# A second buffer for layer 2's activated values, another order in the drain, and two sums moved in round 1

## The diff under test

Layer 2's activated values get a second buffer in the memory of `w_raw[0]`. `signed_h2_ready` and `g2_ready` count halves of a pair, and each half of the maxima waits for its own half of the signed copy. In the drain VectorE takes the maxima of a pair before the difference of the pair before, and the last pair is rounded, subtracted and multiplied by halves. ScalarE rounds x2 (in the last tile behind the signed copy), VectorE only subtracts; in round 1 it does so before layer 1's difference. The two sums of round 1 move from steps 7 and 11 to steps 2 and 4, their gating by VectorE to steps 4 and 6.

```diff
-    signed_h2, g2 = (mem["w_raw"][2][:, 2 * T * n:...] for n in range(2))
+    signed_h2, g2_even, g2_odd = (mem["w_raw"][k][:, at:at + 2 * T]...
+                                  for k, at in ((2, 0), (2, 2 * T), (0, 0)))
+    g2 = [g2_even, g2_odd]
...
+    def in_drain(l2):
+        return isinstance(l2, int) and PAIRS * (NT - 1) - 1 <= l2 < PAIRS * NT
...
+    def late_halves(i, s, later):
+        if not isinstance(i, int) or not 1 <= i <= STATIC:
+            return []
+        return [ROUND_0 + 2 * (i - 1) + n for n in range(2) if ((2, 4) if i == 1 else (7, 11))[n] == s - later]
...
     # TensorE
-                if s in (7, 11) and late_half(i, s // 4 - 1) is not None:
-                    sum_half(pe, late_half(i, s // 4 - 1))
+                for m in late_halves(i, s, 0):
+                    sum_half(pe, m)
...
-                if k >= 2:
+                if 2 <= k <= PAIRS:
                     second(last + k - 2)
+            second_product(1, PAIRS - 1, last_lo_ready).then_inc(g2_used, 1)   # waits for each half
...
     # ScalarE
+        def split_x2(i):
+            act.wait_ge(g1_used, PAIRS * i)
+            wait(act, h2_ready, PAIRS * (i - 1))
+            nc.scalar.copy(x_hi[1][:], acc[0][:, :T]).then_inc(x2_hi_ready, 1)
+
+        def split_g2(l2, at):
+            if isinstance(l2, int) and l2 == PAIRS * NT - 1:
+                for c in range(2):
+                    act.wait_ge(g2_ready, 2 * l2 + c + 1)
+                    wait(act, g2_used, l2 - 1)
+                    nc.scalar.copy(g_hi[1][:, at, c], g2[at][:, c]).then_inc(last_hi_ready, 1)
+            else:
+                act.wait_ge(g2_ready, 2 * l2 + 2)
+                wait(act, g2_used, l2 - 1)
+                nc.scalar.copy(g_hi[1][:, at], g2[at]).then_inc(g2_hi_ready, 1)
...
+                    if s == 1 and (not isinstance(i, int) or 1 <= i < NT):
+                        split_x2(i)
                     if within(l2):
                         ...
-                        last.then_inc(signed_h2_ready, 1)
+                            nc.scalar.activation(signed_h2[:, c], ...).then_inc(signed_h2_ready, 1)
+                    if s == 1 and isinstance(i, int) and i == NT:
+                        split_x2(i)
...
     # VectorE
-            nc.vector.tensor_copy(x_hi[1][:], acc[0][:, :T]).then_inc(x2_hi_ready, 1)
...
+        def activate_g2(l2, pair):
+            wait(dve, g2_lo_ready, l2 - 1)
+            for c in range(2):
+                at = 2 * pair + c
+                dve.wait_ge(signed_h2_ready, 2 * l2 + c + 1)
+                nc.vector.scalar_tensor_tensor(out=g2[pair % 2][:, c], in0=signed_h2[:, c], ...
+                                               op0=ALU.mult, op1=ALU.max).then_inc(g2_ready, 1)
+
+        def split_g2(l2, at):
+            # the last pair by halves, the others whole: g_lo = g2 - g_hi
...
                 if s % 2 == 0:
                     if within(l2):
-                        dve.wait_ge(signed_h2_ready, l2 + 1)
-                        wait(dve, g2_lo_ready, l2)
+                        activate_g2(l2, (s - 4) // 2 % PAIRS)
+                    if in_drain(l2_pair(i, s - 3)):
+                        split_g2(l2_pair(i, s - 3), (s - 6) // 2 % 2)
...
-                    if s in (8, 12) and late_half(i, s // 4 - 2) is not None:
-                        gate_half(dve, late_half(i, s // 4 - 2))
+                    for m in late_halves(i, s, 2 if isinstance(i, int) and i == 1 else 1):
+                        gate_half(dve, m)
...
                 else:
-                    if within(l2):
+                    if within(l2) and not in_drain(l2):
+                        split_g2(l2, (s - 5) // 2 % 2)
+                    if isinstance(i, int) and i == 1 and s == 1:
+                        split_x2(i)
```

More of the change, by code:

```diff
@@ L64, in feed_forward @@
     alpha_sb, sign_sb = mem["alpha_sb"], mem["sign_sb"]
-    signed_h2, g2 = (mem["w_raw"][2][:, 2 * T * n:2 * T * (n + 1)].rearrange("p (c t) -> p c t", c=2) for n in range(2))
+    signed_h2, g2_even, g2_odd = (mem["w_raw"][k][:, at:at + 2 * T].rearrange("p (c t) -> p c t", c=2)
+                                  for k, at in ((2, 0), (2, 2 * T), (0, 0)))
+    g2 = [g2_even, g2_odd]
     x_hi, x_lo = [mem[f"x{k}_hi"] for k in (1, 2)], [mem[f"x{k}_lo"] for k in (1, 2)]
@@ L82, in feed_forward @@
     g1_ready = sem("g1_ready")
+    last_hi_ready, last_lo_ready = sem("last_hi_ready"), sem("last_lo_ready")
     g1_hi_ready, g1_lo_ready = sem("g1_hi_ready"), sem("g1_lo_ready")
@@ L108, in rounds @@
         one_round(NT + 1)
+    def in_drain(l2):
+        return isinstance(l2, int) and PAIRS * (NT - 1) - 1 <= l2 < PAIRS * NT
     def h2_of(l2):
[L111 to L116, removed]
+        return h[0] if in_drain(l2) and l2 % 2 else h[1]
+    def late_halves(i, s, later):
+        if not isinstance(i, int) or not 1 <= i <= STATIC:
+            return []
+        return [ROUND_0 + 2 * (i - 1) + n for n in range(2) if ((2, 4) if i == 1 else (7, 11))[n] == s - later]
     def sync_program(sp):
@@ L145, in first_product, with second_product @@
             return last
-        def second_product(layer, pair):
+        def second_product(layer, pair, chunk_ready=None):
             k = 2 * layer + 1
@@ L150, in second_product @@
             for c in range(2):
+                if chunk_ready is not None:
+                    pe.wait_ge(chunk_ready, c + 1)
                 at = slice((2 * pair + c) * P, (2 * pair + c + 1) * P)
@@ L171, in one_round @@
                             pe.wait_ge(w_lo_ready, PIECES)
-                        wait(pe, signed_h2_ready, l2)
+                        wait(pe, signed_h2_ready, 2 * l2)
                         first_product(1, (s - 3) // 2 % PAIRS, h[1]).then_inc(h2_ready, 1)
@@ L220, in drain @@
             pe.wait_ge(x2_lo_ready, NT)
-            for k in range(PAIRS + 2):
+            for k in range(PAIRS + 1):
                 if k < PAIRS:
-                    pe.wait_ge(signed_h2_ready, last + k - 1)
+                    pe.wait_ge(signed_h2_ready, 2 * (last + k - 1))
                     first_product(1, k, h2_of(last + k)).then_inc(h2_ready, 1)
@@ L254, in one_round @@
                     if within(l2):
-                        act.wait_ge(g2_ready, l2 + 1)
-                        wait(act, g2_used, l2 - 1)
-                        nc.scalar.copy(g_hi[1][:, (s - 4) // 2 % 2], g2).then_inc(g2_hi_ready, 1)
+                        split_g2(l2, (s - 4) // 2 % 2)
                     if s == STEPS - 2 and (not isinstance(i, int) or i < NT - 1):
@@ L271, in one_round @@
                         nc.scalar.copy(w_hi[3][:], w_raw[3]).then_inc(w3_hi_ready, 1)
+                    if s == 1 and (not isinstance(i, int) or 1 <= i < NT):
+                        split_x2(i)
                     if within(l2):
                         act.wait_ge(h2_ready, l2 + 1)
-                        wait(act, g2_ready, l2)
+                        wait(act, g2_ready, 2 * l2)
                         for c in range(2):
                             at = 2 * ((s - 3) // 2 % PAIRS) + c
-                            last = nc.scalar.activation(signed_h2[:, c], h2_of(l2)[:, c, :T], ACT.Copy,
-                                                        scale=sign_sb[:, at:at + 1])
-                        last.then_inc(signed_h2_ready, 1)
+                            nc.scalar.activation(signed_h2[:, c], h2_of(l2)[:, c, :T], ACT.Copy,
+                                                 scale=sign_sb[:, at:at + 1]).then_inc(signed_h2_ready, 1)
+                    if s == 1 and isinstance(i, int) and i == NT:
+                        split_x2(i)
         split_x1(0)
@@ L304, in split_x2 @@
         def split_x2(i):
-            dve.wait_ge(g1_used, PAIRS * i)
-            wait(dve, h2_ready, PAIRS * (i - 1))
-            nc.vector.tensor_copy(x_hi[1][:], acc[0][:, :T]).then_inc(x2_hi_ready, 1)
             dve.wait_ge(x2_hi_ready, i)
@@ L310, in split_x2 @@
                                     ALU.subtract).then_inc(x2_lo_ready, 1)
+        def activate_g2(l2, pair):
[3 more added lines that the diff above has]
+                dve.wait_ge(signed_h2_ready, 2 * l2 + c + 1)
+                nc.vector.scalar_tensor_tensor(out=g2[pair % 2][:, c], in0=signed_h2[:, c],
+                                               scalar=alpha_sb[:, at:at + 1], in1=signed_h2[:, c],
+                                               op0=ALU.mult, op1=ALU.max).then_inc(g2_ready, 1)
+        def split_g2(l2, at):
+            if isinstance(l2, int) and l2 == PAIRS * NT - 1:
+                for c in range(2):
+                    dve.wait_ge(last_hi_ready, c + 1)
+                    nc.vector.tensor_tensor(g_lo[1][:, at, c], g2[at][:, c], g_hi[1][:, at, c].bitcast(FP32),
+                                            ALU.subtract).then_inc(last_lo_ready, 1)
+            else:
+                dve.wait_ge(g2_hi_ready, l2 + 1)
```

(4 more changed lines are left out.)

## The program it belongs to

```python
u = x * v
h = (relu(pos_emb @ w1) @ w2) * window
y = causal_convolution(u, h)          # by FFT in the reference
a = x * y                             # (12480, 128)
g1 = relu(a @ moe_w_in) ** 2
b = g1 @ moe_w_out                    # (12480, 128)
h2 = b @ moe2_w_in
g2 = maximum(h2, 0) + alpha * minimum(h2, 0)
out = g2 @ moe2_w_out
```

## Baseline

| | us |
|---|---|
| median of 3 runs | 1465.05 (1463.61 to 1465.27) |
| the profiled execution | 1467.67, span 1465.9 |
| TensorE busy | 1437.5 (98%) |
| VectorE busy | 1137.1 (78%) |
| ScalarE busy | 1129.7 (77%) |
| TensorE busy in 600 to 1390 us | 788.3 of 790 |
| TensorE busy in 1420 to 1466 us | 32.6 of 46, mean granted clock 0.90 |
| TensorE's waits for the difference of layer 2 (L340) | 10.1 in 9 waits |
| TensorE's wait for the remainder of x2 (L309) | 3.0, once |

### Its profile

The page is one execution under the profiler, slowest core; times in us unless marked ns, Lnnn a source line. Parts: engine busy times, 40 slices in busy tenths (PEclk is TensorE's granted clock), DMA queues, the critical chain, the costliest instruction groups (busy, mean ns, idle before and its releaser), DMA issues.

```text
span 1465.9 us, 20175 instructions
## 1 busy us (share of the span) xinstructions
PE 1437.5 (98%) x6996; PEld 1248.4 (85%) x6996; DVE 1137.1 (78%) x1414; ACT 1129.7 (77%) x1526; POOL 69.1 (5%) x60
## 2 busy tenths in 40 slices
PE   8999999899999999999999999999999999999996
PEld 8998888797888888888888888888888888888875
DVE  6876666446877888777888888888888888888875
ACT  3676677545877788777888888888888888888874
POOL 4510011211000000000000000000000000000000
PEclk9999999989999999999999999999999999999998
DMA  8545977541011001100000000000000000000000
GB/s 253 177 147 163 305 234 252 156 113 45 22 30 29 10 20 30 30 8 8 7 7 7 0 7 7 7 7 7 7 3 4 7 7 7 7 7 7 0 7 14
DMA packets 47014, 79.14 MB, mean 54 GB/s; under 512 B 4697, under 2 KB 29503, under 8 KB 46191
## 3 DMA queue, kind: packets, MB, share of 16 engines
q1 hardware_dynamic: 44622, 68.43, 15.3%
q10 hardware_dynamic: 2208, 9.97, 2.0%
q0 software_dynamic: 128, 0.02, 0.0%
HBM read 59.10 MB, written 19.23 MB: 53 GB/s over the span
## 4 chain that ended last, share of the span: by engine, by line
PE 95%; DVE 2%; ACT 1%; DMA 1%; issue 1%; SPq 0%; DVEq 0%
PE ps L153 13%; PE ps L143 12%; PE ps L155 12%; PE ps L142 12%; PE ps L154 12%; PE ps L144 12%; PE ps L623 6%; PE ps L589 4%; PE ps L685 3%; PE ps L604 3%; PE ps L612 3%; PE ps L597 1%; PE ps L572 1%; DVE stage L321 1%; DVE g_lo L340 1%; ACT g_hi L257 1%
## 5 line engine op out<-in xcount | busy, mean ns | idle before, releaser
L340 DVE TENSOR_TENSOR g_lo<-stage,g_hi 128x960 fp32r<-128x960 f32 x208 | 240.8, 1158 | 145.1 <-ACT g_hi L257 144.0
L153 PE MATMUL ps<-g_hi,w_hi 128*128 128x480 f32 x832 | 321.1, 386 | 15.2 <-DVE g_lo L340 10.1
L143 PE MATMUL ps<-x_hi,w_lo 128*128 128x480 f32 x832 | 318.8, 383 | 0.0
L155 PE MATMUL ps<-g_lo,w_hi 128*128 128x480 f32 x832 | 318.6, 383 | 0.0
L142 PE MATMUL ps<-x_hi,w_hi 128*128 128x480 f32 x832 | 317.4, 382 | 0.0
L154 PE MATMUL ps<-g_hi,w_lo 128*128 128x480 f32 x832 | 317.2, 381 | 0.0
L144 PE MATMUL ps<-x_lo,w_hi 128*128 128x480 f32 x832 | 315.0, 379 | 0.0
L321 DVE SCALAR_TENSOR_TENSOR stage<-stage,alpha_sb 128x480 f32<-128x480 f32 x416 | 279.9, 714 | 34.8 <-ACT stage L277 32.6
L277 ACT ACTIVATE stage<-ps,sign_sb 128x480 f32<-128x480 f32 x416 | 252.0, 657 | 42.8 <-PE ps L144 34.2
L257 ACT CAST g_hi<-stage 128x960 fp32r<-128x960 f32 x208 | 206.5, 993 | 94.8 <-DVE stage L321 94.8
L249 ACT ACTIVATE relu<-ps 128x960 f32<-128x960 f32 x208 | 202.8, 975 | 72.2 <-PE ps L144 60.0
(11 more groups left out here) (52 smaller groups left out, 1173.0 us busy)
## 6 DMA issues: line engine op xcount, KB each, us to landing
work<-dft_back SPq DMA_DIRECT2D x49, 256.0 KB, 3.0
g_dram<-work SPq DMA_DIRECT2D x49, 256.0 KB, 3.5
gt<-g_dram SPq DMA_DIRECT2D x12, 784.0 KB
gt<-x_seq SPq DMA_DIRECT2D x32, 196.0 KB
work<-v_seq SPq DMA_DIRECT2D x32, 196.0 KB
work<-dft_forward SPq DMA_DIRECT2D x49, 128.0 KB, 3.2
x<-x_gate ACTq DMA_DIRECT2D x4, 1560.0 KB, 7.9
out_t<-x SPq DMA_DIRECT2D x26, 240.0 KB, 2.0
```

Of the source, the lines that this page charges most:

```text
L143: nc.tensor.matmul(into[:, c, :T], w_lo[k][:, at], x_hi[layer][:], start=False, stop=False)
L153: nc.tensor.matmul(acc[layer][:, :T], w_hi[k][:, at], hi[:, c], start=first, stop=False)
L155: last = nc.tensor.matmul(acc[layer][:, :T], w_hi[k][:, at], lo[:, c], start=False, stop=end)
L340: nc.vector.tensor_tensor(g_lo[1][:, at], g2, g_hi[1][:, at].bitcast(FP32), ALU.subtract).then_inc(g2_lo_ready, 1)
```

## Forecast, written ahead of the run

The prediction took TensorE to bound the kernel for most of the span. From 1465.05 us it subtracted 4.5 us for round 1 and 1.5 us for the drain, giving 1459.0 us, range 1456.0 to 1461.8 us.

## Timing with the edit

Run time went down by 1.1%.

| | before | after |
|---|---|---|
| median, us | 1464.33 (1463.38 to 1465.27, 4 runs) | 1447.96 (1447.86 to 1448.10, 4 runs) |
| ratio after to before, 95% interval | | 0.9894 (0.9880 to 0.9908) |
| span of the profiled execution | 1465.9 | 1446.1 |

The change takes 16.4 us off; with both kernels run again on another chip the medians differed by 13.9 us (1462.82 against 1448.90). First the page of after: busy times, then the costliest group of VectorE, TensorE's first matmul of a second product, and the weight load that goes with it (x is the count, behind the bar busy us and mean ns, then the idle time before the group and its largest releaser).

What follows compares the result with a forecast made beforehand.

Steps and rivals of the forecast that it cites:

- x2's rounding in the full rounds: Full rounds: moving x2's rounding from VectorE to ScalarE changes nothing, as TensorE never waits there and both engines have idle time.
- Round 1: Round 1, pair 0's second product: 1.85 us less waiting, some 1.2 us left, and 2.7 us of clock, 4.5 us saved.
- The order on VectorE in round 1: Round 1: VectorE subtracts x2 before pair 0's g_lo; counted within the 4.5 us, with no size of its own.
- Drain: Drain: 5.3 us saved by the shorter ring and the last pair, less 1.9 and about 2 at the start: 1.5 us.
- The ring of 3.05 us: Drain, each pair: signed half 0.60, maxima 1.36, rounding 1.00 and gaps, 3.05 us against about 3.67; seven pairs save 4.3 us.
- the start's wait of 3.9 us: Drain's start: pair 199's difference waits for maxima 200, so TensorE waits 3.9 us instead of 1.85, a loss of 1.9 us.
- the clock: Drain, behind the start's wait: about 15 matmuls at half clock, 2.7 us, entered in the sum as about 2.
- the last pair by halves: End of the drain: handling the last pair by halves saves about 1 us.
- The way to the other side: Drain: clock stays at half after the 3.9 us wait, 102 matmuls take 41 us, 1470.7 us; chance of slower 0.04.

## Review

### Why the prediction was wrong

It forecast 1459.0 us, from 1456.0 to 1461.8, by 4.5 us in round 1 and 1.5 us in the drain, from 1465.05 us. The time was 1447.96 us: the direction was right and the size was not, 16.4 us instead of 6.

- **The main cause, missed: x2's rounding in the full rounds.** The step that failed was the first: "outside a few stretches it never waits, so moving the rounding of x2 from VectorE to ScalarE changes nothing in the full rounds". TensorE did wait, in each full round, about 0.26 us for VectorE to be done with x2 (its remainder is read from the accumulator that TensorE wants to overwrite), and 0.07 us more to get going. Rounds 2 to 24 shrank by 2.25 + 6.61 = 8.9 us, over half of the result. Moving only that rounding, in the kernel before, took 7.4 us off these rounds and 7.8 us with the stretch behind them (1455.24 us in place of 1463.38); moving it back in the changed kernel put 7.3 us on them and cost 10.3 us in the medians (1458.26 against 1447.96), about 1 us of it by the clock in the drain. On VectorE the rounding (0.65 us) stood behind layer 1's difference; on ScalarE it runs beside it. The error was in the reading: TensorE busy 788.3 of 790 us was taken for "never waits", but matmul records are drawn 0.38 us long at a pace of 0.22 us, so a gap of up to 0.16 us leaves no trace in busy time, and a longer one only its rest. So 19 rounds at about 0.4 us left only 1.7 us of idle time in that stretch. Two rows had it: the weight loads ahead of these matmuls were idle 52.8 us, 14.6 us of it "issue" in 25 waits (one wait of 2.4 us after the change), and the starts of matmuls at a round's step 3 stood 0.48 us apart. Even a sum would have: the remainder ended at 1006.28 us and the product that waits for it was due at 1006.17.
- **Also missed: the signal by halves in the full rounds.** Each half of the maxima waits only for its own half of the signed copy. Taking this back cost 2.7 us in sixteen full rounds. Moving x2 alone had left 1.43 us of gain there. At a round's start TensorE waits for x1's remainder in the same hidden way: starts 0.25 and then 0.32 us apart before, 0.21 and 0.28 us after, 0.34 and 0.32 us with the signal by halves taken back.
- **Round 1: right.** Forecast 4.5 us, measured 4.8 us. The wait fell from 3.05 to 0.95 us, for which 1.2 was forecast, and the clock stayed up. The size is in part luck: 4.8 us goes by the one profiled execution of before, with 15 matmuls at half clock; in two other kernels with the same round 1 it was about 8, and round 1 took 51.2 us, 3.7 us above after. With the sums put back to steps 7 and 11, 3.3 us of it were lost again: 1.8 us of wait and eight matmuls at half clock. The order on VectorE in round 1, which I counted on as well, costs 0.40 us instead.
- **Drain: right in mechanism but for one wait, low in size.** Forecast 1.5 us less; measured 2.6 us, of which about 0.4 us belongs to round 25. The ring of 3.05 us was measured as 3.08, the start's wait of 3.9 us as 3.54, and the clock did fall behind it. The terms that were off are the clock (about 9 matmuls at half level instead of 15, and none at the very end, where 12 had run so before), the last pair by halves (1 us forecast, 0.01 us measured), and a wait of 2.07 us for pair 200, whose difference now stands behind maxima 201: the forecast had nothing for it, and before had no wait there. The forecast's own sum was loose as well: it worked out 2.7 us for the clock and entered "about 2".
- **Who earns the drain's gain.** The second buffer alone gave about 1 us there, a ring of 3.53 us instead of 3.67, and 0.0009 of the whole, which is within its uncertainty. The new order as the change has it earns nothing: with the old order throughout, and all else kept, the drain is 1.7 us faster (1445.23 us in all). What pays is the signal by halves: without it, in the new order, the drain takes 6.1 us more. The last pair by halves gives 0.01 us. With pair 199 in the old order and the new order from 200 on, the start's wait is 1.67 us, the clock stays up, and the kernel takes 1444.42 us, which its four executions can't tell from the 1445.23 us of the old order throughout.
- **The way to the other side** (half clock to the end, 1470.7 us) did not happen: after the wait of 3.54 us the half level lasted some 3.6 us.

What stays open: what a second accumulator for x2 would give, and why the same wait in the drain, 2.05 to 2.07 us, was followed by half clock in one profiled execution and by full clock in six others. Nor does the length of the wait order the outcomes: behind one of 1.90 us the clock fell, behind one of 2.61 us it stayed up. The runs show that it differs, not by what rule.

### What to carry to other kernels

Before calling TensorE saturated, multiply: a stage of N equal rounds with n matmuls each should take N x n times the spacing of matmuls that follow one another without a gap. In the kernel before that spacing is 0.2174 us, the mean of the starts less than 0.24 us apart between 700 and 1380 us. So a round should take 192 x 0.2174 = 41.74 us, and 42.21 us a round is 0.47 us of waiting, however full the busy column is; after the change it is 41.80 us. Then look at the idle column of the weight loads and at the spacing of starts behind each wait, and see which other engine could do the last operation of a chain whose end is close to its need. When a pair passes through an engine in two instructions, signal after each: taking that out of the changed kernel cost 9.3 us, and a second buffer put into the kernel before gave about 1 us (1461.80 against 1462.82 us). When an engine waits, ask whether it waits for a value or for a place to write to. And do not let an operation that TensorE is waiting for stand behind one that waits for TensorE itself.

### What the runs showed of the hardware

- A rounding of 128 x 480 values from the accumulator took 0.56 us on ScalarE and 0.65 us on VectorE. The 0.09 us between them is not the 0.33 us that a full round gained; the rounding and the difference of layer 1 no longer stood in one queue.
- After waits of 3.54 and 2.72 us the granted clock fell to 1.2 GHz (starts 0.40 us apart), in one case at once and in the other 5 matmuls later, and was back after 8 or 9 matmuls; behind a wait of 3.54 us in the kernel with x2 rounded on VectorE again it took 14. In round 1, 15 ran so behind a wait of 3.05 us in the kernel before, and 8 behind 3.04 us in the one with only x2's rounding moved in the later rounds. After waits of 1.90, 2.05, 2.09 and 2.40 us it fell, after waits of 2.07 us (six profiles, 2.06 or 2.07) and 2.61 us it did not. So a term "the clock falls after a wait" is worth between nothing and 2.7 us (15 x 0.18) each time it is used.
- Behind a wait at full clock the second matmul starts 0.29 to 0.33 us after the first instead of 0.22, about 0.1 us more, also where the wait itself was only 0.03 us (998.26 and 998.58 us in before). Behind each sum of the convolution in rounds 2 to 8 it is 0.30 us as well, where no wait is shown, so the runs don't tell whether the wait or the change of work costs it.
